# Attention and two gated layers in one program: order of steps in the periods of the attention

**Profiler page.** The page is one execution under the profiler, slowest core; times in us unless marked ns, Lnnn a source line. Parts: engine busy times, 40 slices in busy tenths (PEclk is TensorE's granted clock), DMA queues, the critical chain, the costliest instruction groups (busy, mean ns, idle before and its releaser), DMA issues.

```text
span 904.9 us, 15455 instructions
## 1 busy us (share of the span) xinstructions
PE 889.4 (98%) x5646; PEld 831.8 (92%) x5646; DVE 507.4 (56%) x1017; ACT 500.9 (55%) x997; POOL 202.5 (22%) x199
## 2 busy tenths in 40 slices
PE   8989999999999999999999999999999999999998
PEld 6878899999999999999999989999899998999997
DVE  4776865535445445331113688576576576576565
ACT  4566645455444545421232788666576566566665
POOL 9652452443424343211543000000000000000000
PEclk9999999999999999999999999999999999999999
DMA  5775423233232332203310600200200200200001
GB/s 137 190 197 137 105 63 93 67 80 73 54 97 57 78 82 55 66 14 96 118 62 14 235 1 1 70 1 1 70 0 0 70 0 0 70 0 0 35 1 36
DMA packets 52005, 57.09 MB, mean 63 GB/s; under 512 B 25201, under 2 KB 35930, under 8 KB 51946
## 3 DMA queue, kind: packets, MB, share of 16 engines
q1 hardware_dynamic: 51658, 56.10, 22.4%
q10 hardware_dynamic: 288, 0.20, 0.1%
HBM read 37.16 MB, written 9.49 MB: 52 GB/s over the span
## 4 chain that ended last, share of the span: by engine, by line
PE 85%; DVE 1%; ACT 1%; issue 0%; POOL 0%; POOLq 0%; DVEq 0%
PE M_ps L725 8%; PE M_ps L727 8%; PE M_ps L726 8%; PE S_ps L818 5%; PE S_ps L817 5%; PE S_ps L816 5%; PE O_ps L790 4%; PE O_ps L788 4%; PE O_ps L789 4%; PE M_ps L790 4%; PE M_ps L788 4%; PE M_ps L789 4%; PE M_ps L735 3%; PE M_ps L737 3%; PE M_ps L736 3%; PE T_ps L817 2%
## 5 line engine op out<-in xcount | busy, mean ns | idle before, releaser
L725 PE MATMUL M_ps<-x,w_h 128*128 128x288 f32 x576 | 171.2, 297 | 0.5 <-DVE m_tmp L917 0.5
L726 PE MATMUL M_ps<-x,w_l 128*128 128x288 f32 x576 | 169.6, 294 | 0.0
L727 PE MATMUL M_ps<-x,w_h 128*128 128x288 f32 x576 | 169.6, 294 | 0.0
L725 PEld LDWEIGHTS M_ps<-x,w_h 128*128 128x128 f32 x576 | 108.1, 188 | 2.3 <-DVE m_tmp L917 0.7
L726 PEld LDWEIGHTS M_ps<-x,w_l 128*128 128x128 f32 x576 | 108.2, 188 | 0.1
L727 PEld LDWEIGHTS M_ps<-x,w_h 128*128 128x128 f32 x576 | 108.1, 188 | 0.0
L1200 ACT ACTIVATE away<-rest 128x384 f32<-128x384 f32 x96 | 50.5, 526 | 98.9 <-DVE rest L995 98.9
L852 DVE TENSOR_REDUCE neg_max<-S_ps 128x1 fp32r<-128x192 f32 (+4 forms) x160 | 71.1, 483 | 59.3 <-PE S_ps L624 59.1
L1306 POOL TENSOR_TENSOR h_l<-h_f,h_h 128x288 fp32r<-128x288 f32 x48 | 39.7, 826 | 224.0 <-ACT h_h L1133 224.0
L917 DVE TENSOR_TENSOR m_tmp<-M_ps,m_tmp 128x288 f32<-128x288 f32 x48 | 21.9, 457 | 118.3 <-PE M_ps L727 118.2
L1105 ACT ACTIVATE pt_h<-T_ps 128x448 fp32r<-128x448 f32 (+1 forms) x88 | 44.2, 502 | 73.1 <-PE T_ps L674 72.6
(11 more groups left out here) (132 smaller groups left out, 2285.0 us busy)
## 6 DMA issues: line engine op xcount, KB each, us to landing
qk_hl<-qk_hm SPq DMA_DIRECT2D x64, 144.0 KB, 2.5
qk_raw<-qT SPq DMA_DIRECT2D x32, 144.0 KB, 2.9
qk_raw<-kT SPq DMA_DIRECT2D x32, 144.0 KB, 3.2
w_raw<-w SPq DMA_DIRECT2D x12, 384.0 KB, 4.6
y_d<-y_out SPq DMA_DIRECT2D x32, 144.0 KB, 1.8
y_raw<-y_d SPq DMA_DIRECT2D x6, 768.0 KB, 4.7
out<-o_out SPq DMA_DIRECT2D x17, 256.0 KB, 2.1
win_raw<-w_in SPq DMA_DIRECT2D x16, 256.0 KB, 6.9
```

The source lines that it names most:

```text
L725: mm(o, w_h, x_h, start=k == 0, stop=False)
L726: mm(o, w_l, x_h, start=False, stop=False)
L727: last = mm(o, w_h, x_l, start=False, stop=k == KM - 1)
```

**Timings so far.**

- median of 3 runs: 906.62 us (904.78 to 908.18)
- profiled execution: 906.71 us, span 904.9 us
- PE busy: 889.4 us (98%)
- DVE busy: 507.4 us (56%)
- ACT busy: 500.9 us (55%)
- POOL busy: 202.5 us (22%)
- granted TensorE clock: 0.997 of full

**Reference program.**

```python
scores = scale * np.matmul(q, k.transpose(0, 1, 3, 2))        # q, k, v: 4 x 8 x 576 x 64, f32
scores = np.where(block_i >= block_j, scores, -1000000000.0)  # blocks of 64 positions
scores = scores - np.max(scores, axis=-1, keepdims=True)
attn = np.exp(scores)
attn = attn / (np.sum(attn, axis=-1, keepdims=True) + 1e-09)
x = np.matmul(attn, v)                                        # -> 2304 x 512
h = np.maximum(np.maximum(x @ w1, x @ w2), x @ w3)            # 512 -> 768
x = h @ w_out                                                 # 768 -> 512
h = x @ w_in                                                  # 512 -> 2048
out = (h * np.cos(h)) @ w_out2                                # 2048 -> 512
```

**Change tried.** In bare periods TensorE's x2 goes ahead of vA; VectorE does inverse and norm_low ahead of s4, and the sums ahead of W1 and W2 (its x1 to x4 do nothing in bare periods); ScalarE does norm_high ahead of x3, and high_soon and take ahead of W1 and W2. In full periods ScalarE's W1 goes behind take, and one load of inverse sums (item 9) is issued at the end of period 12, not at the start of period 13. The pieces of weights are spread over periods 7 to 13, not 9 to 13.

```diff
@@ -87,25 +87,26 @@
 
 LAG = {"x1": 1, "x2": 1, "x3": 1, "x4": 1, "vA": 2, "vB": 2, "vC": 2, "vD": 2, "take": 2, "sum": 2, "inv": 3, "inv_out": 3,
        "inv_in": 4, "norm0": 5, "norm1": 4, "norm_high": 4, "norm_low": 4, "split": -1, "load": -1, "load_v": 0, "split_v": 1,
-       "sums": 2, "inverse": 3, "spread": 3, "norm": 3, "high_soon": 3, "low_soon": 3}
+       "sums": 2, "inverse": 3, "spread": 3, "norm": 3, "high_soon": 3, "low_soon": 3, "inv_soon": 3}
 
 
 TURNED = H
 SOON = TURNED - 1
+NEXT = TURNED + 1
 SQUARE = 32
 LAG = {"full": LAG, "bare": LAG}
 PE_PERIOD = {
-    "bare": ["s1", "s0", "x1", "vA", "x2", "s4", "x3", "x4", "vB", "m", "vC", "vD"],
+    "bare": ["s1", "s0", "x1", "x2", "vA", "s4", "x3", "x4", "vB", "m", "vC", "vD"],
     "full": ["vA", "s1", "vB", "s0", "x1", "x2", "vC", "vD", "G1", "x3", "s4", "G3", "x4", "m", "G2"],
 }
 DVE_PERIOD = {
-    "bare": ["s1", "s0", "s4", "inverse", "spread", "norm", "norm_low", "W1", "low_soon", "x1", "x2", "x3", "x4", "W2", "sums"],
+    "bare": ["s1", "s0", "inverse", "norm_low", "s4", "spread", "norm", "low_soon", "sums", "W1", "W2"],
     "full": ["s0", "inv", "norm1", "norm0", "x1", "s1", "norm_low", "G1", "x2", "s4", "x3", "G3", "W1", "G2",
              "x4", "W2"],
 }
 ACT_PERIOD = {
-    "bare": ["x1", "x2", "x3", "norm_high", "x4", "m", "W1", "W2", "take", "high_soon"],
-    "full": ["W1", "x1", "x2", "norm_high", "take", "G1", "x3", "split", "G3", "m", "x4", "W2", "G2"],
+    "bare": ["x1", "x2", "norm_high", "x3", "x4", "m", "high_soon", "take", "W1", "W2"],
+    "full": ["x1", "x2", "norm_high", "take", "W1", "G1", "x3", "split", "G3", "m", "x4", "W2", "G2"],
 }
 POOL_PERIOD = {
     "bare": ["q_low", "k_low", "split_v", "split"],
@@ -113,7 +114,7 @@
 }
 SP_PERIOD = {
     "bare": ["load", "copy_k", "W1", "copy_q", "W2", "load_v"],
-    "full": ["inv_in", "load", "G1", "sum", "inv_out", "copy_q", "W1", "load_v", "W2", "copy_k", "G3", "m", "G2"],
+    "full": ["inv_in", "load", "G1", "sum", "inv_out", "copy_q", "W1", "load_v", "W2", "copy_k", "G3", "m", "G2", "inv_soon"],
 }
 
 G_SLOTS = [0] * 11 + [5, 5, 5, 6, 5, 5, 5, 5] + [6, 5, 6, 5, 6, 5, 6, 5] + [6, 5, 6, 5, 5, 5, 5, 5, 5]
@@ -136,7 +137,7 @@
 N_WIDE = 6
 LATER = 16
 
-W_SPLIT = {9: (0, 1, 2), 10: (3,), 11: (4, 5, 6, 7, 8, 9), 12: (10, 11, 12, 13, 14, 15, 16),
+W_SPLIT = {7: (0,), 8: (1,), 9: (2, 3), 10: (4, 5), 11: (6, 7, 8, 9, 10), 12: (11, 12, 13, 14, 15, 16),
            13: (17, 18, 19, 20, 21, 22, 23)}
 W_LOADS = {3: (0,), 4: (1,), 5: (2,), 6: (3,), 7: (4,), 8: (5,), 9: (6, 7), 10: (8, 9), 11: (10, 11, 12, 13),
            12: (14, 15, 16, 17)}
@@ -525,7 +526,7 @@
                     sum_in(n)
                 elif name == "inv_out" and n % 2 and n >= TURNED:
                     inv_out(n)
-                elif name == "inv_in" and n % 2 and n >= TURNED:
+                elif (name == "inv_in" and n % 2 and n > NEXT) or (name == "inv_soon" and n == NEXT):
                     inv_in(n)
                 elif name == "weights":
                     load_wide(n)
```

**Predicted.** The prediction took TensorE, busy for 98% of the span, to bound the kernel. Gains of 5.1 us (3.2 + 1.4 + 0.5) less 3.3 us of new waits gave -1.8 us: 904.8 us, range 901.5 to 907.8.

**Outcome.** The edit hardly moved the run time (+0.39%).

| | before | after |
|---|---|---|
| median | 906.81 us (20 runs) | 909.3 us (20 runs, 907.39 to 915.81) |
| ratio to before, 95% interval | | 1.0039 (1.0027 to 1.0051) |
| profiled execution, span | 906.71, 904.9 us | 907.66, 905.9 us |
| PE busy in the span | 889.4 us | 888.2 us |

The kernel became slower: by 2.5 us between the medians, by 3.5 us (0.39% of 906.8) going by the ratio. The profiled execution of after is the second fastest of its 20 runs, and its span shows only 1.0 us of the loss.

A forecast was written before the change was run, and what follows sets the result against it.

The forecast's parts named there:

- a loss of 3.3 us against a gain of 5.1: Whole change: 5.1 us won from TensorE's waits and slow stretch, 3.3 us given back in periods 7 to 10.
- TensorE bounds the kernel, only its waits and slow stretches count.: Whole span: TensorE is busy for 98% of it, so only its few waits and slow stretches can be won.
- The waits for the turned sums go: 3.2 us.: Periods without groups: the values' first step no longer waits for VectorE's turned sums, four waits, 3.2 us, longest 2.2.
- The half-clock stretch behind them goes: 1.4 us.: TensorE at 67.5 to 69.5 us, period with three weight pieces: the 1.2 GHz stretch goes, an estimated 1.4 us.
- its strongest case for a slower time: The new waits, 3.3 us, each also drop the clock while the removed waits come back behind the earlier normalisation: 909 us.
- The wait of 0.5 us for m_tmp goes.: The earlier load of the inverse sums may take back the 0.5 us wait for m_tmp.
- Periods 7 and 8 lose 0.8 us each.: Periods 7 and 8: weights ahead of the row maxima, one piece pushing them about 1.2 us, cost 0.8 us each.
- 0.3 to 0.4 us to spare ahead of score step 4: Steady period: maxima end at 42.34, next starts at 43.12 after a short score step, leaving step 4 0.3 to 0.4 us.
- Period 9 loses 1.4 us.: Period 9: two weight pieces push the row maxima by 1.8 us, costing about 1.4 us.
- Rounding x ahead of the copy in period 10 costs 0.3 us.: Period 10: rounding x ahead of the copy loses another 0.3 us.
- The sum, -1.8 us.: Whole kernel: gain of 5.1 us less 3.3 us given back, -1.8 us, for 904.8 us.

**Why the prediction was wrong.**

The kernel became slower, 909.3 us against 906.8 (ratio 1.0039), because VectorE's weight pieces now stand between the turned sums and the next item's row maxima, and TensorE's score step 4 (s4) waits for those maxima: 1.1, 1.0 and 3.8 us in periods 7, 8 and 9, where before it never waited there past the start. With VectorE's share of those pieces taken one period later and ahead of the sums, and everything else of the change kept, the waits were gone and the kernel took 904.2 us, 0.9981 of before (0.9967 to 0.9994). With only the weights put back it took 905.2 us (0.9999, interval 0.9979 to 1.0019), and with only the weights' part of the change 908.1 us (1.0022, interval 1.0000 to 1.0045). The loss sits in that part.

The prediction named this mechanism, and mis-sized it: it set a loss of 3.3 us against a gain of 5.1. The trace of the kernel after has 7.6 us of loss there, 5.9 of waits and 1.7 of half clock.

Point by point:

- *TensorE bounds the kernel, only its waits and slow stretches count.* Right: its busy time is 889.4 us before and 888.2 after.
- *The waits for the turned sums go: 3.2 us.* Right: after the change no wait for them is left.
- *The half-clock stretch behind them goes: 1.4 us.* Wrong. The stretch from 67.5 us went with its wait, but one came behind the new wait of 3.84 us: 0.50 to 0.67 of full clock from 73 to 77 us. By the windows' clocks (0.67 for 1 us, 0.50 for 1, 0.56 for 2) that is 1.7 us of lost work. The old one, reckoned in the same way (0.50 for 2 us, 0.68 for 2), was 1.6 us. So between these two executions the clock gained nothing. The sum had no term for slow clock behind the new waits; the prediction named it only in its strongest case for a slower time.
- *The wait of 0.5 us for m_tmp goes.* It did. None of the four kernels with the earlier load of the inverse sums has this wait, and the one without that load (only the weights' part) still has 0.35 us. The load was not tried alone.
- *Periods 7 and 8 lose 0.8 us each.* Near: 1.10 and 0.98 us. One piece pushed the maxima by 1.2 and 1.0 us, about as forecast (1.2). The 0.3 to 0.4 us to spare ahead of score step 4 were not there: they were read in the old order, where a turned score step stood between the values and score step 4. In a period without a piece the step started 0.31 us after the maxima before the change, and 0.14 after it, which is also the time it takes to start when it does wait for them. That the turned step's move did this wasn't tried alone.
- *Period 9 loses 1.4 us.* This term of the sum failed most: it measured 3.84 us. It was worked out with 0.63 us a piece, the price in a stretch where GpSimd was idle. In their new place the two pieces met GpSimd's cast and subtract of a later item, and took 3.43 us. With GpSimd's split of that item made to wait for them they took 1.29 us, TensorE waited 1.70 us, no slow stretch followed, and the kernel took 906.6 us (1.0016, interval 0.9996 to 1.0036).
- *Rounding x ahead of the copy in period 10 costs 0.3 us.* Not in the kernel after, where the wait for the copy was 0.94 us and before 1.14. But with the same rounding ahead of the copy it was 1.54 us (GpSimd's split delayed), 1.78 (pieces a period later) and 1.71 (weights put back), 0.4 to 0.6 more than before. Why it was short in the kernel after stays open.
- *The sum, -1.8 us.* Of the 7.6 us, 3.0 were forecast for these three periods, 2.1 came from GpSimd, 1.7 from the slow clock and 0.8 from the room that wasn't there. In the traces up to the first group: the sums' waits (3.2) and their slow stretch (1.6) gone, 7.6 added, 0.2 less for the copy and 0.5 more in short waits, most of it in the first 23 us. That is +3.1 us, where that point of the trace is 3.5 us later.

The Trainium skill, "SBUF — State Buffer", section "Who interferes with whom", says that a VectorE instruction with two SBUF inputs contends with a GpSimd instruction that reads SBUF, that the shared port pair is an exclusive lock, and that "Issue order, not op shape, decides who blocks." The trace agrees: the pieces, which subtract one SBUF tile from another, ended 0.54 and 0.56 us after the GpSimd instruction that was running had ended, at 69.32 and 71.13 us.

The profiled execution shows 1.0 us of a loss of 3.5. Its mean granted clock was 0.998, and it was the second fastest of 20. Over those 20 runs the time goes with the clock: 908.3 us on average at 0.998 (6 runs), 909.6 at 0.996 (7), 910.6 at 0.994 (5), 912.3 at 0.992 and 915.8 at 0.990 (one each). The kernel before, in the 31 runs beside the experiments, had 904.4 us at 1.000 (5 runs), 905.6 at 0.998 (16), 907.4 at 0.996 (7), 908.3 at 0.994 (3). So at the same clock the kernel after took 2.2 to 2.7 us longer, and it also spent more time at half clock, mean 0.9956 against 0.9975; on 905 us that is an estimated 1.7 us, as much as one such stretch. The two sets come from different sessions, in which the kernel before had medians of 906.8 and 905.3 us, so how the 3.5 us divides between waits and clock stays open. Where in the span the further slow stretches lie, no trace of a slower run of the kernel after shows.

**What to carry to other kernels.**

Moving work behind a late step on an engine that isn't the bottleneck puts it ahead of something else: before counting the gain, look at the next consumer in that engine's list and its slack, and read the slack in the new order. Here it was taken to be 0.3 to 0.4 us, and there was hardly any. Price a moved instruction from a row in which the other engines do what they will do in the new place; a VectorE subtract of two SBUF operands cost 0.69 us alone and up to 1.88 us beside GpSimd. Where such work has slack of a whole period, as these pieces had, taking it a period later and ahead of the late step removes most of both waits: 0.5 us for the sums was left, and none for the maxima past the start.

**What the runs showed of the hardware.**

- A VectorE instruction held up by GpSimd is shown as a longer instruction, not as idle time: 1.63 and 1.88 us for the same 128x512 subtract that took 0.69 elsewhere. The wait view names neither GpSimd nor a wait.
- The slow clock behind a wait did not go by its length alone. TensorE's waits of 1.70 us (with GpSimd's split delayed) and 1.78 us (with the pieces a period later) were followed by full clock. Those of 2.18 us (before), 2.29 us (for a DMA, with the pieces a period later), 2.43 us (with the weights' part alone) and 3.84 us (after) were each followed by several microseconds of lower clock, and so was the one of 1.61 us with the weights put back: 0.79 over 66 to 70 us and 0.78 over 70 to 74. Near the start the same order of work kept full clock in the profiled execution of the kernel after, past a wait of 1.1 us, and had 0.83 from 10 to 20 us in that with GpSimd's split delayed, past a wait of 0.8 us.
